# The second half's x2 transposed on VectorE from a block-wise second load, instead of on TensorE

**Profile.** The page is one execution under the profiler, slowest core; times in us unless marked ns, Lnnn a source line. Parts: engine busy times, 40 slices in busy tenths (PEclk is TensorE's granted clock), DMA queues, the critical chain, the costliest instruction groups (busy, mean ns, idle before and its releaser), DMA issues.

```text
span 721.1 us, 13261 instructions
## 1 busy us (share of the span) xinstructions
PE 684.0 (95%) x5346; PEld 657.0 (91%) x5346; DVE 429.6 (60%) x700; ACT 298.2 (41%) x470; POOL 212.3 (29%) x267
## 2 busy tenths in 40 slices
PE   4787899989999999999999999998999999999998
PEld 3675889979999989999989999998999999999998
DVE  5986657784566765577753457555563464465324
ACT  5773374632465634454611314343432333333311
POOL 1028936531023550041000000064424442442320
PEclk9998899999999999999999999999999999999999
DMA  7798465653015553024036550231023004004001
GB/s 142 153 220 254 58 85 93 85 74 62 24 19 83 77 85 60 12 41 81 13 52 113 91 97 12 77 121 55 12 73 104 23 33 132 23 12 129 4 0 66
DMA packets 183614, 53.20 MB, mean 74 GB/s; under 512 B 168592, under 2 KB 180368, under 8 KB 183264
## 3 DMA queue, kind: packets, MB, share of 16 engines
q1 hardware_dynamic: 176864, 42.10, 29.4%
q0 software_dynamic: 5824, 9.05, 5.6%
q10 hardware_dynamic: 864, 1.18, 0.5%
HBM read 42.86 MB, written 9.44 MB: 73 GB/s over the span
## 4 chain that ended last, share of the span: by engine, by line
PE 75%; DVE 15%; ACT 6%; issue 3%; DMA 0%; DVEq 0%; ACTq 0%; SPq 0%
PE bank L1252 19%; PE bank L1254 19%; PE bank L1253 19%; PE ring_both L1296 2%; PE ring_both L1431 2%; PE bank L1326 2%; DVE hl L1072 2%; PE ring_both L1252 2%; PE ring_both L1254 2%; PE ring_both L1253 2%; DVE scores L1013 2%; PE bank L1320 1%; DVE qkd L992 1%; PE ring_both L1374 1%; DVE qkd L998 1%
## 5 line engine op out<-in xcount | busy, mean ns | idle before, releaser
L475 POOL DMA_DIRECT2D qk_blk<-in_k_dram x128 | 74.0, 587 | 104.0 <-DVE qkd L992 103.4
L1252 PE MATMUL bank<-uth,w1h 128*128 128x384 f32 x288 | 101.5, 353 | 1.9 <-DVE utl L1060 1.3
L729 POOL TENSOR_TENSOR zf<-xa,sincos 128x384 f32<-128x384 f32 x48 | 47.8, 1017 | 180.3 <-ACT sincos L844 180.3
L1252 PE MATMUL bank<-w2h,hh 128*128 128x384 f32 x288 | 99.8, 346 | 0.0
L1253 PE MATMUL bank<-utl,w1h 128*128 128x384 f32 x288 | 99.3, 345 | 0.0
L1254 PE MATMUL bank<-uth,w1l 128*128 128x384 f32 x288 | 99.1, 344 | 0.0
L1253 PE MATMUL bank<-w2l,hh 128*128 128x384 f32 x288 | 97.1, 337 | 0.0
L1254 PE MATMUL bank<-w2h,hl 128*128 128x384 f32 x288 | 97.1, 337 | 0.0
L1072 DVE SCALAR_TENSOR_TENSOR hl<-bank,hh 128x384 fp32r<-128x384 f32 x96 | 52.8, 551 | 64.7 <-ACT hh L809 63.9
L809 ACT ACTIVATE hh<-bank 128x384 fp32r<-128x384 f32 x96 | 45.8, 488 | 94.9 <-PE bank L1254 94.9
L1252 PEld LDWEIGHTS bank<-uth,w1h 128*128 128x128 f32 x288 | 55.4, 192 | 3.7 <-issue 1.9
(11 more groups left out here) (166 smaller groups left out, 1612.1 us busy)
## 6 DMA issues: line engine op xcount, KB each, us to landing
v_in<-in_v_dram SPq DMA_DIRECT2D x24, 192.0 KB, 3.5
xa<-x_spill SPq DMA_DIRECT2D x24, 192.0 KB, 3.6
xr<-x_spill SPq DMA_DIRECT2D x24, 192.0 KB, 3.5
out_dram<-out_t SPq DMA_DIRECT2D x24, 192.0 KB, 1.9
gate_raw<-in_f_logit_dram SPq DMA_DIRECT2D x3, 1152.0 KB, 8.9
x_spill<-u_tile POOLq DMA_DIRECT2D x18, 192.0 KB, 2.4
w_raw<-in_moe_w_ch_dram SPq DMA_DIRECT2D x3, 768.0 KB, 15.7
f_blk<-in_f_logit_dram SPq DMA_DIRECT2D x72, 32.0 KB, 2.5
```

What stands on the lines that cost most here:

```text
L475: queue.dma_start(dst[32 * i:32 * i + 32, p, 8 * half:8 * half + 8, 0:wide], rows.rearrange("(j r) d -> r j d", r=32)).then_inc(loaded[hal ...
L729: ins = pool.tensor_tensor(zf[:, k % 2, i, :], xa[:, k % C, :], sincos[k % 2][:, i, :], ALU.mult)
L1252: pe.matmul(out_ap, wh, xh, start=start, stop=False)
```

**Starting point.**

| | before |
|---|---|
| median of 3 runs | 720.68 us (719.91 to 720.88) |
| profiled execution, its own time | 722.86 us |
| its span in the trace | 721.1 us |
| TensorE matmul busy (PE) | 684.0 us, 95% |
| VectorE (DVE) / ScalarE (ACT) / GpSimd (POOL) busy | 429.6 / 298.2 / 212.3 us |
| chain that ended last: PE / DVE / ACT | 75% / 15% / 6% |
| x2 tile load (xa), 192 KB in one transfer | 3.6 us from issue to landing |
| piece of f (f_blk), 32 KB in short runs | 2.5 us from issue to landing |

**Computes.**

```python
def _moe2_ref(x, w_theta, w_tok_r, w_tok_i, w_ch) -> np.ndarray:
    theta = x @ w_theta
    cos_t, sin_t = (np.cos(theta), np.sin(theta))
    zr = x * cos_t
    zi = x * sin_t
    yr = np.einsum('ts,bsd->btd', w_tok_r, zr)
    yi = np.einsum('ts,bsd->btd', w_tok_i, zi)
    y = yr + yi
    u = x + y
    return (u + np.maximum(u @ w_ch, 0.0)).astype(np.float32)
```

**Change tried.** SyncE loads each x2 tile a second time, in four transfers that put channels 96i to 96i+95 on partitions 32i to 32i+31, as blocks of 32x32 (x_blk). A new step B transposes the blocks on VectorE into xt_raw, and X now splits that into xth and xtl, with no TensorE work. The partitions hold the channels in another order than before, so theta's rows are loaded in that order. x_blk shares its memory with xth, and xt_raw with xtl, so the load of tile n waits for theta's product of tile n-2. xa is still loaded, for z. In the list of steps B is placed ahead of X; X(2) and H(2) of the front are placed one and two steps later. The loads of xa, the stores and the loads of xr are queued in another order.

```diff
-FRONT_AT = [[], [("X", 0)], [("X", 1)], [("H", 0), ("wh", 1, 0)], [("H", 1), ("S", 0)], [("X", 2)], [("Z", 0), ("S", 1)],
-            [("H", 2)], []]
+
+FRONT_AT = [[], [("B", 0), ("X", 0)], [("B", 1), ("X", 1)], [("H", 0), ("wh", 1, 0)], [("H", 1), ("S", 0)], [("B", 2)],
+            [("X", 2), ("Z", 0), ("S", 1)], [("B", 3)], [("H", 2)]]
...
             out += ahead("X") + ahead("Z", k + AHEAD - 1) + mix[0:3] + ahead("H")
             if begins:
 
                 out += [("wh", 1, k + 2)] if k + 2 < C else [("ch", 0)]
-            out += mix[3:5] + ahead("S") + mix[5:6]
+            out += mix[3:5] + ahead("S") + mix[5:6] + ahead("B", k + AHEAD + 1)
...
             out += mix[5:6] + ahead("H") + [("O", 2), ("T", 4), ("O", 3), ("T", 5)] + ahead("S")
-            out += [("O", 4), ("O", 5)]
+            out += [("O", 4), ("O", 5)] + ahead("B", k + AHEAD + 1)
...
+            with ExitStack() as raw:
+                x_blk = sb("x_blk", [P, NXS, 4, KD, 32], FP32, raw)
             xth = sb("xth", [P, NXS, KD, P], F32R, two)
+            with ExitStack() as raw:
+                xt_raw = sb("xt_raw", [P, NXS, KD, P], FP32, raw)
             xtl = sb("xtl", [P, NXS, KD, P], F32R, two)
...
-                    sp.dma_start(theta_raw[:, :, :], w_theta.rearrange("(k p) n -> p k n", p=P)
-                                 ).then_inc(s_theta, 16)
+
+                    for i in range(4):
+                        sp.dma_start(theta_raw[32 * i:32 * i + 32, :, :],
+                                     w_theta[96 * i:96 * i + 96, :].rearrange("(k c) n -> c k n", c=32)
+                                     ).then_inc(s_theta, 16)
 

...
+            def load_xb(n):
+                b, k = n // C, n % C
+                if n >= 2:
+                    sp.wait_ge(pe_n, h_fill(n - 2) + 1)
+                for i in range(4):
+                    sp.dma_start(x_blk[32 * i:32 * i + 32, n % NXS, :, :, :].rearrange("r j k c -> r j (k c)"),
+                                 x2_dram[b, k * P:(k + 1) * P, 96 * i:96 * i + 96]
+                                 .rearrange("(j r) e -> r j e", r=32)).then_inc(s_xb[n % NXS], 16)
+
             sp.wait_ge(pe_m, UPS_DONE)
             for kk in range(C):
                 sp.wait_ge(s_x2[kk], 16)
+                if kk < 2:
+                    load_xb(kk)
                 load_x2(0, kk)
+            load_xb(2)
+            load_xb(3)
 
             sp.wait_ge(dve_m, NM * B + M_FREE)
             for n in range(C):
                 sp.wait_ge(s_x2[n], 16 * (B - 1))
                 sp.wait_ge(s_x2_last[n], 16)
+            load_xb(AHEAD + 1)
...
-            for b in range(B - 1):
-                for kk in range(C):
-                    load_x2(b + 1, kk)
-                for m in range(C):
-                    store_out(b, m)
-                    load_xr(b + 1, m)
-            for m in range(C):
-                store_out(B - 1, m)
+            for n in range(B * C):
+
+                if n == 0:
+                    for kk in range(AHEAD - 1):
+                        load_x2(1, kk)
+                if n + C + AHEAD - 1 < B * C:
+                    load_x2((n + C + AHEAD - 1) // C, (n + C + AHEAD - 1) % C)
+                if n % C == C - 1:
+                    for m in range(C):
+                        store_out(n // C, m)
+                        if n < B * C - 1:
+                            load_xr(n // C + 1, m)
+                if n + AHEAD + 2 < B * C:
+                    load_xb(n + AHEAD + 2)
...
-                if step[0] in ("X", "T"):
+                if step[0] == "X":
+                    n = C * b + step[1]
+                    act.wait_ge(dve_xt, n + 1)
+                    act.activation(xth[:, n % NXS, :, :], xt_raw[:, n % NXS, :, :], ACT.Copy).then_inc(act_xt, 1)
...
+                elif step[0] == "B":
+                    n = C * b + step[1]
+                    dve.wait_ge(s_xb[n % NXS], 16 * 4 * (n // NXS + 1))
+                    dve.transpose(xt_raw[:, n % NXS, :, :].rearrange("p k (j c) -> p j k c", c=32),
+                                  x_blk[:, n % NXS, :, :, :]).then_inc(dve_xt, 1)
+                elif step[0] == "X":
+                    n = C * b + step[1]
+                    dve.wait_ge(act_xt, n + 1)
+                    dve.tensor_tensor(xtl[:, n % NXS, :, :], xt_raw[:, n % NXS, :, :],
+                                      xth[:, n % NXS, :, :].bitcast(FP32), ALU.subtract).then_inc(dve_xl, 1)
...
-                if step[0] == "X":
-                    pe.wait_ge(s_xa[i % C], 16 * (b + 1 + i // C))
-                    transposed(xa[:, i % C, :])
-                elif step[0] == "H":
+                if step[0] == "H":
                     if phase == 0:
                         pe.wait_ge(dve_theta, 1)
-                    pe.wait_ge(dve_n, NN * b + FILLS[phase][("X", i)] + 1)
-                    square(ring(), xth, xtl, thh, thl).then_inc(pe_n, 1)
+                    n = C * b + i
+                    pe.wait_ge(dve_xl, n + 1)
+                    square(ring(), lambda kk: xth[:, n % NXS, kk, :], lambda kk: xtl[:, n % NXS, kk, :], thh, thl
+                           ).then_inc(pe_n, 1)
...
```

More of the change, by code:

```diff
@@ L204, in second @@
                 out += ahead("X") + [("wh", 1, 1), ("Z", 1), ("S", 2)] + mix[0:4] + ahead("H") + [("wh", 1, 2)]
-                out += mix[4:5] + ahead("Z", k + AHEAD - 1) + ahead("S") + mix[5:6]
+                out += mix[4:5] + ahead("Z", k + AHEAD - 1) + ahead("S") + mix[5:6] + ahead("B", k + AHEAD + 1)
                 continue
@@ L221, in numbered, with h_fill @@
     return {s: n for n, s in enumerate((s for s in steps if s[0] in kinds), base)}
[L226 to L231, removed]
-assert len(FILLS[1]) == NN and NN % 2 == 0
+NN = 2 * C
+FILLS = []
+for _steps, _n in ((FRONT_UNDER + FRONT, 0), (second(False), AHEAD), (second(True), AHEAD)):
+    FILLS.append(numbered(_steps, ("H", "T"), _n))
+assert len(FILLS[1]) == NN and NN % 2 == 0
+def h_fill(n):
+    if n < AHEAD:
+        return FILLS[0]["H", n]
+    b, k = (n - AHEAD) // C, (n - AHEAD) % C + AHEAD
+    return NN * b + FILLS[2 if b == B - 1 else 1]["H", k]
 def program(nc, q, k, v, f_logit, U, V, w_ch1, w_ch2, w_theta, w_tok_r, w_tok_i, w_ch, out):
@@ L456, in program @@
         s_xr = [sem(f"xr_loaded{n}") for n in range(C)]
+        s_xb = [sem(f"x_blocks_loaded{n}") for n in range(NXS)]
+        dve_xt, act_xt, dve_xl = sem("dve_x_transposed"), sem("act_x_high"), sem("dve_x_low")
         pe_n, pe_mix = sem("pe_ring_n"), sem("pe_mixed")
@@ L727, in z_product @@
                 pool.wait_ge(act_sc, C * b + k + 1)
+                pool.wait_ge(s_xa[k % C], 16 * (b + 1 + k // C))
                 for i in range(2):
@@ L820, in w_high @@
                 if step[0] == "th":
-                    act.wait_ge(s_theta, 16)
+                    act.wait_ge(s_theta, 16 * 4)
                     act.activation(thh[:, :, :], theta_raw[:, :, :], ACT.Copy).then_inc(act_theta, 1)
@@ L851, in second_act @@
             def second_act(b, step, phase):
-                if step[0] in ("X", "T"):
+                if step[0] == "X":
+                    n = C * b + step[1]
+                    act.wait_ge(dve_xt, n + 1)
+                    act.activation(xth[:, n % NXS, :, :], xt_raw[:, n % NXS, :, :], ACT.Copy).then_inc(act_xt, 1)
+                elif step[0] == "T":
                     n = FILLS[phase][step]
                     act.wait_ge(pe_n, NN * b + n + 1)
-                    high = (xth if step[0] == "X" else u2th)[:, step[1] % 2, :, :]
-                    act.activation(high, blocks(ring_n[n % 2]), ACT.Copy).then_inc(act_xh, 1)
+                    act.activation(u2th[:, step[1] % 2, :, :], blocks(ring_n[n % 2]), ACT.Copy).then_inc(act_xh, 1)
                 elif step[0] == "S":
@@ L1108, in second_dve @@
                                       ).then_inc(dve_u2, 1)
-                elif step[0] in ("X", "T"):
+                elif step[0] == "B":
[8 more added lines that the diff above has]
+                                      xth[:, n % NXS, :, :].bitcast(FP32), ALU.subtract).then_inc(dve_xl, 1)
+                elif step[0] == "T":
                     slot = step[1] % 2
[L1111 to L1114, removed]
+                    dve.wait_ge(act_xh, C * b + step[1] + 1)
+                    dve.tensor_tensor(u2tl[:, slot, :, :], blocks(ring_n[FILLS[phase][step] % 2]),
+                                      u2th[:, slot, :, :].bitcast(FP32), ALU.subtract).then_inc(dve_n, 1)
                 elif step[0] == "H":
@@ L1423, in square @@
                     for kk in range(KD):
-                        ins = three(to[:, 0:DM], th[:, step[1] % 2, kk, :], tl[:, step[1] % 2, kk, :], mh[:, kk, :],
-                                    ml[:, kk, :], kk == 0, kk == KD - 1)
+                        ins = three(to[:, 0:DM], th(kk), tl(kk), mh[:, kk, :], ml[:, kk, :], kk == 0, kk == KD - 1)
                     return ins
@@ L1465, in second_pe @@
```

(3 more changed lines are left out.)

**After the run.** Change in run time: +0.75%.

| | before | after |
|---|---|---|
| median | 720.61 us (719.91 to 720.88, 5 runs) | 725.48 us (724.33 to 729.20, 5 runs) |
| ratio to before, 95% interval | | 1.0075 [1.0053, 1.0096] |
| profiled execution / span | 722.86 / 721.1 us | 725.20 / 723.5 us |

The change made the kernel slower by 0.75%. The profiled execution of before ran 2.2 us above its median, with a lower granted clock in its first 85 us (0.90 against 0.94). So the stages are compared from the first theta product on: 461.14 us to the end before, 458.22 us after, that is 259.96 us against 265.28 us, 5.3 us more.

The account below looks back on a forecast made before the run. The prediction took TensorE to bound the kernel: 720.7 us, less 8.0 for the removed transposes, less 1.5 of an earlier wait, plus 0.3 at batch ends, gave 711.5 us, range 708.8 to 716.5.

Parts of the forecast that it names:

- Three transposes cost 0.33 us of TensorE per tile, 8 us in all: On TensorE, removing three transposes per x2 tile saves about 0.33 us each tile, 8.0 us over 24 tiles.
- TensorE is busy for 59.9 us of 60, so what leaves its stream leaves the time, as long as each tile arrives ready: From 500 us on, TensorE sets the time; work removed there shortens it if x2 tiles arrive ready for theta's product.
- The added work is VectorE's transpose and the loads: Added per tile: a 0.48 us VectorE transpose, 11.5 us over 24 tiles, and four 48 KB loads landing in about 3 us.
- The wait of 2.2 us between 460 and 500 us hangs behind ScalarE's store at tile 2, and 1.5 us of it comes back: TensorE's wait for xtl of tile 2, behind ScalarE's store and copy; an earlier-loaded block gives back 1.5 of 2.2 us.
- VectorE is half idle, so 11.5 us more on it are free: On VectorE, about half busy from 500 us, 24 added transposes take 11.5 us; the sum adds nothing for them.
- The strongest way to slower: Late block loads hold VectorE before its transpose; theta's product waits 0.7 us more at 20 tiles, 725.5 us; slower 0.06.
- 0.3 us in all at three batch ends, for the load queued behind six stores: At three batch ends, the load for two tiles on waits for the last of six stores; 0.3 us allowed.

**Why the prediction was wrong.**

The forecast was 711.5 us; the change gave 725.48 us. **The main cause is the place of the split in the engines' lists.** The split of a tile (ScalarE's copy xth, VectorE's subtraction xtl) stood behind the sines of the tile before, and those behind its range reduction. So theta's product of a tile could not start before all of them were done; this is called the tie below. The range reduction in turn was held in each step until about 0.2 us after GpSimd's subtraction, which follows the sines by way of GpSimd's product. That loop took 8.92 us a step where TensorE's own work takes 7.81 us, and theta's product waited 13.2 us at 13 tiles, against 2.2 us at one before. With the transpose and the split alone put one step ahead in the lists, and every load, transpose and operation kept, the kernel took 712.24 us (ratio to before 0.9886 [0.9865, 0.9907]), with 1.3 us of such waits.

The place was the same before the change, and the loop was there too: its steps took 8.55 to 8.57 us, against TensorE's 8.14, and the lead that xtl has over theta's product came back only at each batch's end. The change made TensorE's step shorter and the loop longer.

Point by point:

- *Three transposes cost 0.33 us of TensorE per tile, 8 us in all.* Right. A step without a wait takes 7.81 us against 8.14 us before, and once the tie was lifted the whole gain arrived.
- *TensorE is busy for 59.9 us of 60, so what leaves its stream leaves the time, as long as each tile arrives ready.* This is the step that failed, by its condition, which I did not check. A busy TensorE does not tell how far behind it the next limit lies. In the kernel before, xtl was done only 1.9 us ahead of theta's product early in a batch and 1.1, 0.6, 0.2 and 0.05 us ahead in the steps that follow; these are distances between the end of xtl and the start of the product in its trace. The last is no lead at all: where theta's product waits, it starts 0.05 us behind xtl, and that step already took 8.38 us. Taking 0.33 us a step from TensorE and adding to the loop used the lead up.
- *The added work is VectorE's transpose and the loads.* The forecast priced the transpose (0.48 us; measured 0.57) and said nothing of the subtraction, which now reads SBUF twice. Beside GpSimd's product it takes 1.20 us instead of 0.56, and the product 2.28 us instead of 1.96. The transpose cost the chain nothing, since it was done 1.2 us before ScalarE came to it. With the transpose's result in PSUM, the subtraction was back at 0.56 us and the step in which theta's product waits fell from 8.92 to 8.61 us: 0.31 us a step for the slower subtraction. It did not lift the tie, and where the tie was lifted the subtraction stayed at 1.20 us without harm.
- *The wait of 2.2 us between 460 and 500 us hangs behind ScalarE's store at tile 2, and 1.5 us of it comes back.* Wrong tile. The wait is at 490.62 us, at tile 4 (counted from 0), with ScalarE's copy directly behind the sines of tile 3. It was the tie, visible before the change; it grew to 3.2 us. ScalarE, kernel before, timeline:

```profile
487.96 0.53 ACT L838 ACTIVATE fold<-angle 128x384 f32<-128x384 f32 x1 [2.61 <-DVE angle L1134]
488.57 0.52 ACT L842 ACTIVATE sincos<-angle 128x384 f32<-128x384 f32 x1
489.00 0.60 ACT L844 ACTIVATE sincos<-fold,halfpi 128x384 f32<-128x384 f32 x1
489.51 0.47 ACT L856 ACTIVATE xth<-ring_both 128x384 fp32r<-128x384 f32 x1
```

- *VectorE is half idle, so 11.5 us more on it are free.* True of the share, and beside the point: what counts is where in VectorE's list the piece stands.
- *The strongest way to slower was late block loads, with 725.5 us.* The number came out almost exactly, by luck, since the way was another. VectorE waited for a block load once, for 1.3 us at the first tile; the loads landed in 1.9 us at the median. With the split one step ahead it waited for them longer, 3.4 us at seven tiles, and the time still fell.
- *0.3 us in all at three batch ends, for the load queued behind six stores.* No wait for a load showed there.

The sum, per batch (from a batch's fourth theta product to the same place of the next): 60.74 us before, 61.94 after, 58.41 with the split one step ahead. The six tiles' transposes are worth 6 x 0.33 = 2.0 us; the changed kernel lost those and 1.2 us more. In the first batch the interval went from 64.19 to 66.55 us; with the split ahead it was 60.99 us.

A control on the other side: the kernel before with two of the three transposes of each tile left out, and nothing added, took 715.49 us. A later batch gained 0.42 us of the 1.3 us that 6 x 0.22 would give, and the steps at its end were bound at 8.35 to 8.56 us; 3.0 us came from the first batch, where the wait of 2.2 us shrank to 0.35 us. So even without the slower subtraction the tie takes a good part of the gain in the later batches.

What stays open: how the loss divides between the slower subtraction and the tie without it. With the transpose's result in PSUM the waits for xtl fell to 6.3 us at 9 tiles, but that run had to move other steps as well, which brought 6.2 us of new waits at the batch ends, and it took 725.81 us. An estimate from its steps: a later batch took 62.57 us, and the interval at its end, 17.78 us, is 2.24 us longer than in the changed kernel; without that excess it would be 60.3 us. By this the slower subtraction costs about 1.6 us a batch and the tie alone 1.9 us: with the tie alone most of the gain would be gone, and the slower subtraction makes a loss of it.

**What to carry to other kernels.**

Before counting work taken from the busiest engine as time, measure the distance between the end of each operand's last producer and the consumer's start, tile by tile. When it shrinks along a batch, as here from 1.9 to 0.05 us, a second loop is behind that is longer than the busiest engine's step (8.55 against 8.14 us), and the gain ends where the distance does. When a helper step is moved to another engine, also ask whether its place in the in-order lists still makes sense: here the data for the split lay ready in SBUF, and it still waited for another tile's sines. Placing it one step earlier turned a loss of 0.75% into a gain of 1.1%.

**What the runs showed of the hardware.**

A subtraction on VectorE of 128x384 took 0.56 us with one operand in PSUM, also beside GpSimd's product; with both in SBUF it took 0.55 to 0.56 us when GpSimd's product did not run beside it and 1.20 us when that had begun 0.2 us earlier, and the two products then took 2.28 us instead of 1.96. The range reduction's operation in SBUF alone (turn from turn) went from 0.36 to 1.34 and 1.73 us beside GpSimd's subtraction and ended 0.2 us after it, while the operations with a PSUM operand stayed at 0.55 to 0.56 us. The Trainium skill, page "SBUF — State Buffer", section "Who interferes with whom", says that a VectorE instruction with two SBUF inputs contends with a GpSimd instruction that reads SBUF; the subtraction agrees, with 1.20 against 0.56 us. What I had not expected is that the stall does not vanish when one operation is spared: with the subtraction's source in PSUM, the next operation that met GpSimd took 0.39 us longer.

Three transposes of 128x128 in a stream of matmuls cost 0.33 us of TensorE's time together, though each is listed at 0.27 us: a step without them took 7.81 instead of 8.14 us.
